# An attention stage and two feed-forward stages as one software pipeline: the lag from y1 to u cut from two steps to one

**Profiler page.** One profiled execution on the slowest core, in us unless ns is written; L12 is line 12 of the kernel. 1 busy time (PEld: TensorE's weight loads), 2 busy tenths in 40 slices (PEclk: granted clock), 3 DMA queues, 4 the chain that ended last, 5 costly groups with the idle time before them and its releaser, 6 DMA issues.

```text
span 951.5 us, 14156 instructions
## 1 busy us (share of the span) xinstructions
PE 940.4 (99%) x4541; PEld 769.1 (81%) x4541; DVE 780.3 (82%) x782; ACT 792.1 (83%) x887; POOL 521.7 (55%) x274
## 2 busy tenths in 40 slices
PE   9899999999999999999999999999999999999997
PEld 6568888888888888888888888888888888888886
DVE  5888888888888888888788888888888888888786
ACT  4588888888888888888888888888888888888896
POOL 0566565555565565555555555555555556555565
PEclk9999999999999999999999999999999999999999
DMA  9310101101001001001001001001000000000000
GB/s 332 106 47 10 23 3 21 23 1 23 17 6 22 11 11 22 11 11 22 11 11 22 11 11 22 10 12 22 8 14 19 9 15 14 13 18 5 12 12 16
DMA packets 74443, 24.03 MB, mean 25 GB/s; under 512 B 58272, under 2 KB 69680, under 8 KB 74160
## 3 DMA queue, kind: packets, MB, share of 16 engines
q1 hardware_dynamic: 73920, 23.61, 9.8%
q10 hardware_dynamic: 496, 0.07, 0.0%
HBM read 10.61 MB, written 6.39 MB: 18 GB/s over the span
## 4 chain that ended last, share of the span: by engine, by line
PE 95%; DVE 1%; ACT 1%; DMA 1%; issue 1%; SPq 1%; POOL 0%; DVEq 0%
PE y_ps L418 18%; PE y_ps L423 18%; PE y_ps L419 18%; PE u_ps L418 9%; PE u_ps L423 9%; PE u_ps L419 9%; PE t_ps L609 9%; PE y_ps L630 1%; DMA x_nat<-in_x 1%; PE u_ps L437 1%; PE u_ps L449 1%; PE t_ps L437 1%; SPq L376 0%; PE u_ps L540 0%; DMA hw<-hw_halves 0%
## 5 line engine op out<-in xcount | busy, mean ns | idle before, releaser
L1155 POOL TENSOR_TENSOR gate_lo<-gate,gate_hi 128x1024 fp32r<-128x1024 f32 (+1 forms) x199 | 468.7, 2355 | 383.4 <-ACT gate_hi L796 383.4
L1041 DVE SCALAR_TENSOR_TENSOR gate<-u_ps,angle 128x1024 f32<-128x1024 f32 (+1 forms) x196 | 237.3, 1211 | 83.0 <-ACT angle L770 82.8
L776 ACT ACTIVATE turns<-u_ps 128x1024 int32<-128x1024 f32 (+1 forms) x197 | 200.0, 1015 | 123.5 <-PE u_ps L423 122.3
L999 DVE SCALAR_TENSOR_TENSOR angle<-turns,u_ps 128x1024 f32<-128x1024 int32 (+1 forms) x197 | 236.4, 1200 | 63.0 <-ACT turns L776 60.0
L1016 DVE SCALAR_TENSOR_TENSOR relu_lo<-t_ps,relu_hi 128x1024 fp32r<-128x1024 f32 (+1 forms) x195 | 231.9, 1189 | 0.9 <-ACT relu_hi L782 0.9
L796 ACT ACTIVATE gate_hi<-gate 128x1024 fp32r<-128x1024 f32 (+1 forms) x199 | 207.0, 1040 | 1.4 <-DVE gate L1041 1.3
L770 ACT ACTIVATE angle<-angle 128x1024 f32<-128x1024 f32 (+1 forms) x200 | 207.5, 1037 | 0.6 <-DVE angle L999 0.4
L782 ACT ACTIVATE relu_hi<-t_ps 128x1024 fp32r<-128x1024 f32 (+1 forms) x195 | 195.0, 1000 | 3.3 <-PE t_ps L609 3.3
L418 PE MATMUL y_ps<-relu_hi,wo_both 128*128 128x512 f32 (+1 forms) x402 | 154.6, 386 | 0.0
L419 PE MATMUL y_ps<-relu_hi,wo_both 128*128 128x512 f32 (+1 forms) x402 | 154.0, 384 | 0.0
L418 PE MATMUL y_ps<-gate_hi,wo_both 128*128 128x512 f32 (+1 forms) x398 | 153.3, 386 | 0.3 <-ACT gate_hi L796 0.3
(11 more groups left out here) (152 smaller groups left out, 759.2 us busy)
## 6 DMA issues: line engine op xcount, KB each, us to landing
out<-out_stage SPq DMA_DIRECT2D x96, 64.0 KB, 2.2
a_t<-a_turned SPq DMA_DIRECT2D x352, 16.0 KB, 1.8
x_nat<-in_x SPq DMA_DIRECT2D x9, 512.0 KB, 9.2
wi<-in_moe_w_in SPq DMA_DIRECT2D x2, 1024.0 KB, 14.7
x_nat<-in_x SPq DMA_DIRECT2D x6, 256.0 KB, 4.5
hw<-hw_halves SPq DMA_DIRECT2D x12, 64.0 KB, 2.0
a_t<-a_turned SPq DMA_DIRECT2D x12, 8.0 KB, 1.8
x_nat<-in_x SPq DMA_DIRECT2D x1, 96.0 KB, 10.9
```

The costliest lines, as they stand in the source:

```text
L776: act.activation(turns[:, c.ring, :, 0:c.width()], u_banks(c), ACT.Identity, bias=0.25).then_inc(turns_set, 1)
L999: dve.scalar_tensor_tensor(out=angle[:, c.ring, :, 0:wide], in0=turns[:, c.ring, :, 0:wide], scalar=0.25, in1=u_banks(c), op0=ALU.subtract ...
L1041: dve.scalar_tensor_tensor(out=gate_of(e), in0=u_banks(e), scalar=TWO_PI, in1=angle[:, e.ring, :, 0:e.width()], op0=ALU.mult, op1=ALU.mult ...
L1155: pool.tensor_tensor(lo[:, 0:n], gate_of(g)[:, 0:n], hi[:, 0:n], ALU.subtract).then_inc(gate_lo_set, 1)
```

**Old kernel.**

| what | value |
|---|---|
| median of 3 runs | 952.64 us |
| profiled execution: time, span | 953.23 us, 951.5 us |
| PE busy | 940.4 us (99%) |
| ACT busy | 792.1 us (83%) |
| DVE busy | 780.3 us (82%) |
| POOL busy | 521.7 us (55%) |
| chain that ended last | PE 95% |
| turns, ACT, 128x1024 | x197, mean 1015 ns |
| sine (angle, ACT), 128x1024 | x200, mean 1037 ns |
| angle, DVE, 128x1024 | x197, mean 1200 ns |
| gate, DVE, 128x1024 | x196, mean 1211 ns |
| relu_lo, DVE, 128x1024 | x195, mean 1189 ns |

**Reference program.**

```
def reference(x, inducing, w_in, w_out, alpha, w_in2, w_out2):   # x: 12480 x 128, inducing: 32 x 128
    I = inducing
    h = softmax(I @ x.T / sqrt(128)) @ x              # 32 x 128
    a = softmax(x @ h.T / sqrt(128))                  # 12480 x 32
    x1 = a @ h
    t = x1 @ w_in                                     # 12480 x 2048
    y1 = (max(t, 0) + alpha * min(t, 0)) @ w_out      # 12480 x 128
    u = y1 @ w_in2                                    # 12480 x 2048
    return (u * cos(u)) @ w_out2                      # 12480 x 128
```

**Change tried.** All lags behind y1 are one smaller: u starts in step 9 of a tile in place of 10, its gate's halves in 10, y2 in 11. On VectorE y1_lo is placed ahead of relu_lo of the same step in place of behind it. In u of a tile's first pair the four matmuls on y1_hi come first and the two on y1_lo last. In the very first u step (step 9 of the run) u, turns and angle stand behind t and y1, relu_hi and relu_lo in place of ahead of them. t of step 9 goes to the t bank and so waits for relu_lo of step 8; before, that t had u banks of its own. The drain, the output transposes and the splitting of the weights are moved one step earlier to match.

```diff
-LAG_C = 10
-LAG_G = 11
-LAG_D = 12
+LAG_C = 9
+LAG_G = 10
+LAG_D = 11
...
-    DRAIN = 2
+    DRAIN = 1
...
         def t_banks(a):
             early = a.static and a.pairs() < SPREAD and a.ring == 1
-            if early and a.pairs() == SPREAD - 1:
-                return u_ps[:, 2:4, 0:a.width()]
             return (u_ps[:, 0:2] if early else t_ps)[:, :, 0:a.width()]
...
 # TensorE, in step(I, q, p); SPREAD = LAG_C
+                def whole_u():
                     if c.pair == 0:
                         pe.wait_ge(y1_hi_set, c.tile(1))
                         if c.static and c.number() == 0:
-                            pe.wait_ge(relu_lo_set, SPREAD - 2)
+                            pe.wait_ge(relu_lo_set, SPREAD - 1)
...
+                    v_hi, v_lo = y1_hi[:, c.slot, 0:c.width()], y1_lo[:, c.slot, 0:c.width()]
+                    if c.pair == 0:
+                        for k in range(2):
+                            with_hi(u_banks(c)[:, k, :], wi2_hi[:, k], wi2_lo[:, k], v_hi, True)
                         pe.wait_ge(y1_lo_set, c.tile(1))
+                        for k in range(2):
+                            mm = with_lo(u_banks(c)[:, k, :], wi2_hi[:, k], v_lo, True)
...
+                if c.exists() and s != LAG_C:
+                    whole_u()
                 a = At(I, q, p, 0)
...
-                    wait(pe, relu_lo_set, a.pairs(-1) if s is not None and s <= SPREAD else a.pairs())
-                    if s == SPREAD - 1:
-                        pe.wait_ge(s2_turned, len(JOBS) - 1)
+                    wait(pe, relu_lo_set, a.pairs(-1) if s is not None and s < SPREAD else a.pairs())
...
                     mm.then_inc(y1_mm, 1)
+                if s == LAG_C:
+                    whole_u()
...
 # ScalarE
+                if c.exists() and s != LAG_C:
+                    whole_turns()
...
                     act.activation(relu_hi[:, a.ring, :, 0:a.width()], t_banks(a), ACT.Relu).then_inc(relu_hi_set, 1)
+                if s == LAG_C:
+                    whole_turns()
...
 # VectorE
+                if c.exists() and s != LAG_C:
+                    whole_angle()
...
+                y1_lower()
                 a = At(I, q, p, 0)
...
                                              ).then_inc(relu_lo_set, 1)
-                y1_lower()
+                if s == LAG_C:
+                    whole_angle()
...
 # GpSimd
-                    if 6 <= s <= 9:
-                        w_in2_lo(s - 6)
+                    if 5 <= s <= 8:
+                        w_in2_lo(s - 5)
```

More of the change, by code:

```diff
@@ L264, in last_steps @@
         def last_steps(I, q, p):
-            return NP * (2 * I + q - NT) + p if isinstance(I, int) and 2 * I + q >= NT else -1
+            return NP * (2 * I + q - NT) + p if isinstance(I, int) and 2 * I + q >= NT - 1 else -NP
         def u_banks(c):
@@ L562, in step @@
                 s = step_number(I, q, p)
-                if c.exists():
+                def whole_u():
                     if c.pair == 0:
@@ L571, in step @@
                             pe.wait_ge(s2_turned, len(JOBS))
-                            pe.wait_ge(relu_lo_set, SPREAD)
                     if c.static and c.number() == NT - 1 and c.pair == 0:
@@ L578, in step @@
                         wait(pe, gate_set, c.pairs(-1))
[L580 to L583, removed]
+                    v_hi, v_lo = y1_hi[:, c.slot, 0:c.width()], y1_lo[:, c.slot, 0:c.width()]
+                    if c.pair == 0:
+                        for k in range(2):
+                            with_hi(u_banks(c)[:, k, :], wi2_hi[:, k], wi2_lo[:, k], v_hi, True)
                         pe.wait_ge(y1_lo_set, c.tile(1))
[L585 to L589, removed]
+                        for k in range(2):
+                            mm = with_lo(u_banks(c)[:, k, :], wi2_hi[:, k], v_lo, True)
+                    else:
+                        for k in range(2):
+                            b = 2 * c.pair + k
+                            with_hi(u_banks(c)[:, k, :], wi2_hi[:, b], wi2_lo[:, b], v_hi, True)
+                            mm = with_lo(u_banks(c)[:, k, :], wi2_hi[:, b], v_lo, True)
+                    mm.then_inc(u_mm, 1)
+                if c.exists() and s != LAG_C:
+                    whole_u()
                 a = At(I, q, p, 0)
@@ L668, in y2_lo @@
                     mm.then_inc(y2_mm, 1)
-                if drain in (1, 2):
+                if drain in (0, 1):
                     y2_lo(At(I, q, p, LAG_D + 1))
-                if drain in (4, 5):
+                if drain in (3, 4):
                     y2_lo(At(I, q, p, LAG_D + 2))
-                if drain == 4:
+                if drain == 3:
                     y2_hi(At(I, q, p, LAG_D + 1))
-                d = At(I, q, p, LAG_D + 2 * (drain > 5))
-                if d.exists() and drain not in (3, 4, 5):
+                d = At(I, q, p, LAG_D + 2 * (drain > 4))
+                if d.exists() and drain not in (2, 3, 4):
                     y2_hi(d)
-                    if drain not in (0, 1, 2):
+                    if drain not in (-1, 0, 1):
                         y2_lo(d)
@@ L772, in step, with whole_turns @@
                 c = At(I, q, p, LAG_C)
-                if c.exists():
+                s = step_number(I, q, p)
+                def whole_turns():
                     act.wait_ge(u_mm, c.pairs(1))
@@ L798, in step @@
                     sine()
-                s = step_number(I, q, p)
                 if s is not None:
@@ L984, in store @@
                     o = At(I, q - 2, p, 0)
-                    if p == (3 if narrow else 6 if drain >= NP else 4) and o.exists():
+                    if p == (2 if narrow else 5 if drain >= NP else 3) and o.exists():
                         dve.wait_ge(y2_mm, o.tile(NP, NP))
@@ L994, in step, with whole_angle @@
                     store()
-                if c.exists():
+                def whole_angle():
                     dve.wait_ge(turns_set, c.pairs(1))
@@ L1166, in step @@
                         w_out1(3)
-                    if 6 <= s <= 9:
-                        w_in2_lo(s - 6)
-                    if s in (10, 12, 14, 16):
-                        w_out2_lo((s - 10) // 2)
+                    if 5 <= s <= 8:
+                        w_in2_lo(s - 5)
+                    if s in (9, 11, 13, 15):
+                        w_out2_lo((s - 9) // 2)
                 two = Two(I)
```

**Effect.** Run time went up by 0.91%.

The changed kernel takes 961.44 us (median of six runs) against 952.96 us before (median of six), on the same chip. The ratio is 1.0091, with a 95% interval of 1.008 to 1.0103. The kernel is slower by 8.5 us by the medians of six, and by 7.8 us with 960.76 us. The profiled execution took 960.76 us with a span of 958.6 us, 7.1 us more span than before. Forecast were 956.1 us and a range of 953.4 to 958.4 us.

A forecast was written before the change was run, and what follows sets the result against it. The prediction took TensorE to bound the kernel and summed 952.64 + 0.7 (mid-run) + 3.5 (fill) - 0.7 (drain) = 956.1 us, range 953.4 to 958.4 us.

The forecast's parts named there:

- TensorE bounds the kernel; a shorter pipeline pays only at the ends: Whole run: TensorE is busy 99% of the span, so one step less pays only at the fill and in the drain.
- The mid-run chain just fits, 0.03 us a tile, +0.7 us in all: Mid-run: y1_hi, y1_lo and relu_lo take about 2.55 us against TensorE's 2.56 us until t; 0.03 us in 24 tiles.
- In the fill t waits 2.6 us for relu_lo, then 1.3 us for the gate and 0.9 us for relu_lo again: Fill, from t of step 9 on: these new waits, less about 1.3 us of former waits, cost +3.5 us.
- u itself finds y1_hi ready: Mid-run: u does not wait for y1_hi; no cost was set for it.
- -0.7 us: Drain: one step less may save about 0.7 us of TensorE's waits, perhaps 3 us in all.
- The way to "not slower": Fill's stall made good later, drain gives back 2 to 3 us, mid-run free: about 952.8 us; within 0.2% had chance 0.17.

**Why the prediction was wrong, and where it held.**

**The outcome and its main cause.** The change made the kernel 8.5 us slower (961.44 against 952.96 us, ratio 1.0091). Slower was forecast, but by 3.5 us. TensorE is the bound, the change takes none of its work away, and it makes TensorE wait for relu_lo: VectorE now makes y1_lo ahead of relu_lo, so the end of y1, y1_hi, y1_lo, relu_lo and the next t form one chain. In mid-run that costs 4.4 us in 22 waits, one in a tile, and in the fill, together with the new place of the first u, 4.8 us; the shorter drain gives 1.0 us back. That the order is the cause in mid-run was shown from both sides. With the old lag of ten steps and only y1_lo moved ahead of relu_lo, the kernel took 957.19 us against 952.68 us and mid-run grew by 3.7 us, with 20 such waits. With the changed kernel and one 0.225 us matmul of other work moved ahead of t, it took 957.33 us, the mid-run waits were gone and mid-run took 831.7 us in place of 835.8 us.

**"TensorE bounds the kernel; a shorter pipeline pays only at the ends": held.** Nothing in mid-run became faster, and the drain gave 1.0 us where 0.7 was forecast.

**"The mid-run chain just fits, 0.03 us a tile, +0.7 us in all": this step failed.** The length of the chain was right: 2.55 us forecast, and 2.56 us measured, from the listed end of y1 at 504.87 to t's weight load at 507.43. The time at which it had to be done was wrong. The forecast counted to the start of t's matmul, 2.56 us behind y1. But the weights of t are loaded 0.23 us ahead of that matmul (498.62 against 498.85), and the load stands behind the same wait; so only 2.33 us were there. Of this gap of 0.23 us, 0.20 us were lost in each of 22 tiles, 4.4 us from one y1_hi to the other, where 0.7 us were forecast. The count of matmuls agrees: in the 790 us in the middle 19 fewer start, and 19 x 0.226 = 4.3 us. The Trainium skill, "TensorE: Matmul & The Clock Gate", section "Architectural detail: the array is 16× 32×32, not 1× 128×128", says that TensorE's queue can pull weight loads ahead of matmuls in flight. The trace agrees for a t that waits for nothing, and shows that a t that waits for relu_lo gets its load at 507.43, no earlier than its matmul.

**"In the fill t waits 2.6 us for relu_lo, then 1.3 us for the gate and 0.9 us for relu_lo again": the places held, the size was too small.** The trace notes 2.54, 1.65 and 1.14 us at exactly these places. As a sum, 4.8 us of waits less 1.3 us of former ones gave 3.5 us, and the fill lost 4.8 us. Counted by when TensorE could have started, the three waits hold it up by 2.7, 1.8 and 1.3 us, 5.8 us in all, against about 1.1 us before; so the new waits are what was set 1 us too low. With relu_lo first again in that one step the kernel took 958.92 us and the fill 1.7 us less; with the first u back ahead of t besides, 957.28 us and 1.6 us less again. So both parts of the new order in the fill cost about what their waits say, and what the last 1.5 us of the fill's loss come from was not taken apart.

**"u itself finds y1_hi ready": held.** y1_hi ends at 505.52 and its first matmul starts at 506.07, at once behind y2. But with the lag of nine steps neither order on VectorE is free: with relu_lo first in mid-run TensorE waited for y1_lo in place of t, 20 times for 0.5 us, and the kernel took 966.47 us.

**What the sum came to.** Forecast +0.7, +3.5 and -0.7 us, together +3.5. The traces have +4.4, +4.8 and -1.0, and -1.1 us at the start that varies from kernel to kernel: +7.1 us of span. The profiled executions differ by 7.5 us. The medians of all six runs differ by 8.5 us; that of the changed kernel holds one run of 3373.6 us, and without it the difference is 7.8 us. Two of the others, at 962.13 and 962.45 us, had a mean granted clock of 0.998 where the three at 960.46 to 960.76 us had 1.0. The way to "not slower" that was named (fill made good, drain 2 to 3 us) did not come about.

**What to carry to other kernels.**

- When a chain has to be ready for a matmul, count to the start of its weight load and not to that of the matmul; where an engine is said to be busy throughout, look at the weight loads' waits and at how many matmuls start in a fixed stretch.
- A pipeline lag is slack for the slowest chain through it. If the bounding engine does not wait in mid-run, a shorter lag can win only at the ends (1.0 us here), and it can cost in every tile, as it did here with either order on VectorE.
- Such a loss can be repaired with work of the bounding engine that does not need the last link of the chain and is put ahead of the wait: here one matmul of 0.225 us, which waits for y1_lo but not for relu_lo, gave back 4.1 of 4.4 us.

**What the runs showed of the hardware that was not expected.**

After the first of the long waits in the fill TensorE's clock fell in one profiled run. It is that of the changed kernel with relu_lo ahead of y1_lo in mid-run only, so with the fill as in the change. Its windows read (stretch, length, busy time of PE, PEld, DVE, ACT and POOL with their numbers of instructions, granted clock, DMA share, GB/s):

```profile
60.00:66.00 6.00, 4.49 (x20) 3.37 (x18) 3.75 (x8) 4.46 (x8) 5.55 (x8) 1.00 0.01 3
66.00:70.00 4.00, 2.97 (x10) 2.38 (x11) 2.12 (x2) 2.60 (x4) 3.57 (x4) 0.79 0.00 0
70.00:74.00 4.00, 4.00 (x15) 3.22 (x14) 0.65 (x2) 1.02 (x1) 0.00 (x0) 0.79 0.00 0
74.00:78.00 4.00, 2.39 (x11) 1.68 (x10) 2.87 (x4) 3.31 (x4) 0.00 (x0) 1.00 0.00 0
```

TensorE had stood still for 2.54 us up to 67.03. The mean granted clock is then 0.79 in both stretches, which is a mixture of the two levels of 1.2 and 2.4 GHz: in windows of 1 us it is 0.64, 0.50, 0.50 and 0.65 from 68 to 72 us and 1.00 on both sides of that. From 68.30 to 71.70 us a matmul starts every 0.42 to 0.43 us in place of every 0.226 us, and the fill of this run is 1.6 us longer than that of the changed kernel. The profiled run of the changed kernel had the same wait of 2.54 us and a granted clock of 1.00 from 60 to 80 us. So had the run with one matmul moved ahead of t. The same wait can be followed by a slower clock or not; that the wait is what brought the clock down was not shown. The 1.6 us fit the spread of 960.46 to 962.45 us between the runs of the changed kernel, but its two slower runs have no trace, so that their clock fell at this place was not shown either.
